# First units and first quad reordered across the engines, in a fused retention and two-layer MLP kernel

**Profiler page.** One profiled execution on the slowest core, in us unless ns is written; L12 is line 12 of the kernel. 1 busy time (PEld: TensorE's weight loads), 2 busy tenths in 40 slices (PEclk: granted clock), 3 DMA queues, 4 the chain that ended last, 5 costly groups with the idle time before them and its releaser, 6 DMA issues.

```text
span 1088.2 us, 14491 instructions
## 1 busy us (share of the span) xinstructions
PE 1074.1 (99%) x5574; PEld 886.9 (82%) x5574; DVE 677.5 (62%) x1029; ACT 517.3 (48%) x846; POOL 226.1 (21%) x270
## 2 busy tenths in 40 slices
PE   7999999999999999999999999999999999999998
PEld 5778888887888888788887888888888888888887
DVE  4877674566666455666656766636766636766632
ACT  5687763236665323665664544444332344332332
POOL 4777722300000230000150677400000000000000
PEclk9999999999999999999999999999999999999999
DMA  9445553433332442432253633650422350422111
GB/s 343 155 184 213 211 201 130 146 117 136 136 111 98 160 146 87 156 111 99 81 194 91 269 133 146 223 184 1 173 92 113 136 184 1 162 103 113 68 39 39
DMA packets 44596, 149.12 MB, mean 137 GB/s; under 512 B 4720, under 2 KB 5104, under 8 KB 42480
## 3 DMA queue, kind: packets, MB, share of 16 engines
q1 hardware_dynamic: 44528, 148.20, 38.2%
HBM read 106.24 MB, written 41.94 MB: 136 GB/s over the span
## 4 chain that ended last, share of the span: by engine, by line
PE 91%; DVE 3%; ACT 3%; SPq 1%; issue 1%; DMA 1%; POOL 0%; DVEq 0%; ACTq 0%
PE bank L526 13%; PE bank L528 13%; PE bank L530 13%; PE bank L559 8%; PE bank L560 8%; PE bank L561 8%; PE bank L555 8%; PE bank L556 8%; PE bank L557 8%; PE bank L432 2%; PE bank L459 2%; PE bank L455 1%; PE bank L477 1%; DMA raw<-in_w1u 1%; ACT work L1054 1%
## 5 line engine op out<-in xcount | busy, mean ns | idle before, releaser
L526 PE MATMUL bank<-x_hi,tw 128*128 128x512 f32 x672 | 262.1, 390 | 2.7 <-ACT work L1027 1.3
L530 PE MATMUL bank<-x_hi,tw 128*128 128x512 f32 x672 | 261.6, 389 | 0.0
L528 PE MATMUL bank<-x_lo,tw 128*128 128x512 f32 x672 | 261.6, 389 | 0.0
L555 PE MATMUL bank<-g_hi,wd_hi 128*128 128x512 f32 x384 | 152.4, 397 | 2.1 <-DVE g_lo L793 2.1
L526 PEld LDWEIGHTS bank<-x_hi,tw 128*128 128x128 f32 x672 | 126.1, 188 | 30.4 <-issue 3.2
L556 PE MATMUL bank<-g_lo,wd_hi 128*128 128x512 f32 x384 | 149.7, 390 | 0.0
L557 PE MATMUL bank<-g_hi,wd_lo 128*128 128x512 f32 x384 | 149.7, 390 | 0.0
L560 PE MATMUL bank<-wd_lo,g_hi 128*128 128x512 f32 x384 | 149.5, 389 | 0.0
L559 PE MATMUL bank<-wd_hi,g_hi 128*128 128x512 f32 x384 | 149.5, 389 | 0.0
L561 PE MATMUL bank<-wd_hi,g_lo 128*128 128x512 f32 x384 | 149.5, 389 | 0.0
L530 PEld LDWEIGHTS bank<-x_hi,tw 128*128 128x128 f32 x672 | 126.2, 188 | 26.2
(11 more groups left out here) (96 smaller groups left out, 1393.9 us busy)
## 6 DMA issues: line engine op xcount, KB each, us to landing
tw<-t_scratch SPq DMA_DIRECT2D x64, 896.0 KB, 6.3
t_scratch<-tw SPq DMA_DIRECT2D x16, 1792.0 KB, 7.5
work<-x_scratch SPq DMA_DIRECT2D x24, 256.0 KB, 3.5
raw<-in_w1u SPq DMA_DIRECT2D x16, 256.0 KB, 3.2
wd_raw<-in_w1d SPq DMA_DIRECT2D x8, 512.0 KB, 8.7
q_sb<-in_q_t SPq DMA_DIRECT2D x16, 256.0 KB, 2.7
k_sb<-in_k_t SPq DMA_DIRECT2D x16, 256.0 KB, 3.7
v_sb<-in_v_n SPq DMA_DIRECT2D x16, 256.0 KB, 3.0
```

Of the source, the lines that this page charges most:

```text
L526: nc.tensor.matmul(to[:, :], w[:, kt, 0, i, :], x_hi[:, i, kt, :], start=opens, stop=False, skip_group_check=True)
L528: nc.tensor.matmul(to[:, :], w[:, kt, 0, i, :], x_lo[:, i, kt, :], start=False, stop=False, skip_group_check=True)
L530: last = nc.tensor.matmul(to[:, :], w[:, kt, 1, i, :], x_hi[:, i, kt, :], start=False, stop=kt == 1, skip_group_check=True)
L555: nc.tensor.matmul(to[i][:, :], wd_hi[:, f, cols], g_hi[:, slot, :], start=opens, stop=False)
```

**Old kernel.**

| | us |
|---|---|
| measured, median of 3 | 1090.5 (1090.4 to 1090.51) |
| the profiled execution | 1089.99, its span 1088.2 |
| TensorE matmuls busy in the span | 1074.1 (99%) |
| VectorE / ScalarE / GpSimd busy | 677.5 / 517.3 / 226.1 |
| TensorE in 0 to 5 us | 3.19 of 5.00 |
| share of the chain that ended last: TensorE / DVE / ACT | 91% / 3% / 3% |
| one conversion of an up-weights item (line 1005) / of a pair of down weights (line 1013) on ACT | 0.94 / 1.04 |
| last two rows copied on DVE (line 924), together | 1.37 |

**Task.**

```python
# retention, B=4, H=8, S=768, D=64
for t in range(S):
    state = gamma * state + einsum('bhd,bhe->bhde', k[:, :, t], v[:, :, t])
    y[:, :, t] = scale * einsum('bhd,bhde->bhe', q[:, :, t], state)
x = y.transpose(0, 2, 1, 3).reshape(B * S, H * D)      # 3072 x 512
h = x @ w_in;  x = (h * cos(h)) @ w_out                # 512 -> 2048 -> 512
h = x @ w_in2                                          # second layer
g = where(h >= 1, h, where(h <= -1, 0, (h + 1) ** 2 / 4))
out = g @ w_out2
```

**Patch.** On TensorE the outer products of a prologue unit come right behind its outputs, ahead of the scores of unit u + 2; the warm-up reads another tile. The load of the first weights moves behind q and k of unit 6 (loads of v 5 and kn 5 come after it). POOL scales q of units 3 to 6, then sums one weight item, scales q 7, and sums the next; its two x3 differences come together ahead of their low parts. ACT converts the first weights later, copies the state of unit 0 earlier, and makes the copy of P1 behind p6, p5 and p3's first high part; the conversions of the fourth item and of the first down weights move into the first quad. On DVE the second mask, the sums of unit 7 and the state update of unit 7 come earlier, and in a first quad (q = 0) of every span the sums H21 and H12 come ahead of a low part and a gate. The down weights of layer 2's first pair are made one stage later and each half is released by itself. Scores of a later span's first unit wait for two fewer rows. The last row is copied in two halves, which go out on two queues.

```diff
...
 LAST_OF = {half: max(n for n, item in enumerate(DOWN) if item[0] == half) for half in (1, 2)}
+HALVES = [slice(0, D // 2), slice(D // 2, D)]
 ROWS_2 = [QUADS - 2, FT - 2, QUADS - 1, FT - 1]
...
                 for i in range(4):
-                    if s == SPANS - 1 and half == 2 and i >= 2:
-                        sp.wait_ge(last_rows_done, i - 1)
-                    else:
-                        sp.wait_ge((rows1_done, rows2_done)[half - 1], 4 * s + i + 1)
+                    sp.wait_ge((rows1_done, rows2_done)[half - 1], 4 * s + i + 1)
                     tile = work[:, X21 + i, :] if half == 1 else late[:, ROWS_2[i], :]
...
                 load_k(u)
+                if u == 6:
+                    load_weights(0)
                 load_v(u - 1)
                 load_kn(u - 1)
-                if u == 5:
-                    load_weights(0)
             load_v(AHEAD - 1)
...
                         load_wd(1, q)
-            store_rows(SPANS - 1, 2)
+            s, chunk = SPANS - 1, C - 1
+            for i in range(3):
+                if i == 1:
+                    sp.wait_ge(last_rows_done, 1)
+                else:
+                    sp.wait_ge(rows2_done, 4 * s + (1 if i == 0 else 2))
+                sp.dma_start(out_rows[i, chunk], late[:, ROWS_2[i], :]).then_inc(rows2_out[i], 16)
+            sp.wait_ge(last_rows_done, 2)
+            sp.dma_start(out_rows[3, chunk][:, HALVES[0]], late[:, ROWS_2[3], HALVES[0]]).then_inc(rows2_out[3], 16)
             for i in range(4):
                 sp.wait_ge(rows1_out[i], 16 * SPANS)
-                sp.wait_ge(rows2_out[i], 16 * SPANS)
+                sp.wait_ge(rows2_out[i], 16 * (SPANS if i < 3 else SPANS + 1))
 
...
                     if u % AHEAD == 0:
-                        pe.wait_ge(rows1_done, 4 * (u // AHEAD))
+                        pe.wait_ge(rows1_done, 4 * (u // AHEAD) - 2)
                     else:
...
                 if s % PAIRS == 0 and half == 1:
-                    pe.wait_ge(wdlo_done, QUADS * layer + f % QUADS + 1)
+                    pe.wait_ge(wdlo_done, 2 * (QUADS * layer + f % QUADS) + (1 if f < QUADS else 2))
                 if opens and half == 1 and s == 0:
...
                 for _ in range(count):
-                    nc.tensor.matmul(banks[7][:, :], state[:, 1, 0, :], state[:, 1, :, :].rearrange("p b t -> p (b t)"),
+                    nc.tensor.matmul(banks[7][:, :], state[:, 0, 0, :], state[:, 0, :, :].rearrange("p b t -> p (b t)"),
                                      start=True, stop=True)
 
-            pe.wait_ge(zeroed, 2)
+            pe.wait_ge(zeroed, 1)
             warm_up(WARM_UP)
...
                 outputs(u)
+                outer(u)
                 scores(u + 2)
-                outer(u)
             outputs(AHEAD - 2)
...
                     split_low(s, "p4", kt)
+                    if s == 0:
+                        x_sum(s, "s2", 1)
+                        x_sum(s, "s1", 1)
                     if s:
...
                         gate_low(s - 1, *lows.pop(0))
-                    x_sum(s, "s2", kt)
-                    x_sum(s, "s1", kt)
                     if s:
+                        x_sum(s, "s2", kt)
+                        x_sum(s, "s1", kt)
                         x3_sum(s, kt)
...
                     finish(s, q - 1)
+                if s == 0 and q == 0:
+                    update_state(AHEAD - 1)
+                    angle(s, q, 0)
                 sum_u2(s, q)
...
                     sum_u3(s, q)
-                angle(s, q, 0)
+                if s or q:
+                    angle(s, q, 0)
                 if q:
...
                     gate(s, q, 0)
-                if s == 0 and q == 0:
-                    update_state(AHEAD - 1)
                 sum_h22(s, q)
...
                     gate(s, q, 0)
+                    sum_h21(s, q)
                     gate_low(s, 1, q)
...
                     gate_low(s, 1, q)
-                gate(s, q, 1)
-                sum_h21(s, q)
-                sum_h12(s, q)
+                    gate(s, q, 1)
+                    sum_h21(s, q)
+                    sum_h12(s, q)
+                else:
+                    sum_h12(s, q)
+                    gate(s, q, 1)
 
...
             mask(0)
+            mask(1)
             dve.wait_ge(table_rest, 16)
             scale_q(2)
-            mask(1)
             for u in range(AHEAD):
...
                                 split_low(s + 1, name, kt)
-            for i in (2, 3):
-                dve.wait_ge(rows_ready, i + 1)
-                nc.vector.tensor_copy(late[:, ROWS_2[i], :], up_banks(SPANS - 1)[i][:, :]).then_inc(last_rows_done, 1)
+            dve.wait_ge(rows_ready, 2)
+            nc.vector.tensor_copy(late[:, ROWS_2[1], :], up_banks(SPANS - 1)[1][:, :]).then_inc(last_rows_done, 1)
+            dve.wait_ge(rows_ready, 4)
+            for part in HALVES:
+                nc.vector.tensor_copy(late[:, ROWS_2[3], part], up_banks(SPANS - 1)[3][:, part]).then_inc(last_rows_done, 1)
 
...
                     split_high(s, "p4", kt)
+                    split_high(s, "p6", kt)
+                    split_high(s, "p5", kt)
                     if i == 7 and s == 0:
                         split_high(s, "p3", 0)
-                    split_high(s, "p6", kt)
-                    if i == 7 and s == 0:
                         copy_p1(0, 0)
-                    split_high(s, "p5", kt)
-                    if i == 7 and s == 0:
                         split_high(s, "p3", 1)
...
             def rows_second(s):
-                if s < SPANS - 1:
-                    act.wait_ge(down_done, ND * (s + 1))
-                for i in range(4 if s < SPANS - 1 else 2):
-                    if s == SPANS - 1:
-                        act.wait_ge(rows_ready, i + 1)
+                act.wait_ge(down_done, ND * (s + 1))
+                for i in range(4):
                     nc.scalar.activation(late[:, ROWS_2[i], :], up_banks(s)[i][:, :], ACT.Copy).then_inc(rows2_done, 1)
+
+            def last_rows():
+                for i in (0, 2):
+                    act.wait_ge(rows_ready, i + 1)
+                    nc.scalar.activation(late[:, ROWS_2[i], :], up_banks(SPANS - 1)[i][:, :], ACT.Copy).then_inc(rows2_done, 1)
+                act.wait_ge(last_rows_done, 3)
+                act.dma_start(out_rows[3, C - 1][:, HALVES[1]], late[:, ROWS_2[3], HALVES[1]]).then_inc(rows2_out[3], 16)
 
...
                     rows_second(s - 1)
+                if q == 0 and s == PAIRS:
+                    wd_high(1, 0)
                 if q:
...
                 turns(s, q, 0)
+                if s == 0 and q == 0:
+                    t_high(3)
                 curve(s, q, 0)
+                if s == 0 and q == 0:
+                    wd_high(0, 0)
                 if more:
...
                 operands(0, u)
+                if u == 0:
+                    copy_state(u)
                 if u < 6:
                     scale_k(u + 1)
-                if u < KT:
+                if 0 < u < KT:
                     copy_state(u)
+                if u == 4:
+                    t_high(0)
                 if u == 5:
+                    t_high(1)
                     scale_k(7)
-                if u in (3, 4, 5):
-                    t_high(u - 3)
-            t_high(3)
-            wd_high(0, 0)
+            t_high(2)
             for s in range(SPANS):
...
                                 t_high(weight_item(QUADS * PAIRS + 1, n - 1))
-                            if n == 3:
-                                wd_high(1, 0)
-            rows_second(SPANS - 1)
+            last_rows()
 
...
                 for f in (q, q + QUADS):
-                    last = nc.gpsimd.tensor_tensor(wd_lo[:, f, :], wd_raw[:, f, :], wd_hi[:, f, :].bitcast(F32), ALU.subtract)
-                last.then_inc(wdlo_done, 1)
+                    nc.gpsimd.tensor_tensor(wd_lo[:, f, :], wd_raw[:, f, :], wd_hi[:, f, :].bitcast(F32),
+                                            ALU.subtract).then_inc(wdlo_done, 1)
 
...
                 nc.gpsimd.tensor_tensor(x, x, work[:, SUM2 + kt, :], ALU.subtract).then_inc(x3_summed, 1)
+
+            def first_x3_low(kt):
+                x = work[:, X12 + kt, :]
                 pool.wait_ge(x3hi_done, kt + 1)
...
             pool.wait_ge(table_rest, 16)
-            for u in range(3, 6):
+            for u in range(3, AHEAD - 1):
                 scale_q(u)
             t_sums(0)
+            scale_q(AHEAD - 1)
             t_sums(1)
-            scale_q(6)
-            scale_q(7)
             t_low(0)
...
             t_sums(3)
-            t_low(2)
             first_x3(0)
             first_x3(1)
+            first_x3_low(0)
+            first_x3_low(1)
+            t_low(2)
             t_low(3)
...
                     n = QUADS * s + q + 1
+                    if q == 0 and s == PAIRS:
+                        wd_low(1, 0)
                     if made(s) and 0 < q < QUADS - 1:
...
```

(1 more changed line is left out.)

**Forecast.** Around the change TensorE was not the bound: it idled for POOL's late scaling of q 6, then trailed ACT and DVE to about 68 us. Terms 4.2 - 1.0 + 1.1 = 4.3 us, taken as 4.1, gave 1086.4 us, range 1084.7 to 1088.8.

**Effect.** About level: a run takes 0.33% less time than it did.

The changed kernel took 1087.38 us (median of 7, 1087.06 to 1087.5) beside 1090.51 us for the kernel before: a ratio of 0.9967 with an interval of 0.9956 to 0.9977, 3.1 us less by the medians. Its profiled execution took 1087.41 us with a span of 1085.6 us, 2.6 us less than the span before.

A forecast was written before the change was run, and what follows sets the result against it.

The forecast's parts named there:

- The 2.48 us gap before the scores of unit 6 and the 1.7 us of low clock close: Prologue, TensorE: q 6 loaded ahead of the weights and scaled before them closes gap and low clock, 4.2 us.
- The wait for the copy of P1 grows from 1.3 to about 2.3 us: First quad: ACT copies P1 behind POOL's first x3 difference, so TensorE's wait grows, minus 1.0 us.
- ACT "now" copies P1 behind POOL's x3 difference: First quad, ACT: the copy of P1 now follows that difference; given as reason for the wait growing to about 2.3 us.
- the x3 difference "little earlier than before": POOL: one scaling of 1.27 us now between two weight sums, so the first x3 difference comes little earlier.
- The wait of 1.1 us for H22 goes: First quad: TensorE's wait for DVE's sum goes because state update and other sums stand earlier, 1.1 us.
- What the start wins is kept behind 68 us: After about 68 us TensorE is nearly gapless, so the start's gain is kept; no separate size.
- The later moves lie where TensorE does not wait: Later moves, such as layer 2's down weights, lie where TensorE does not wait; no gain booked.
- The last row's copy in halves is worth 0.2 us at most: End of kernel: splitting the last row's copy gains at most 0.2 us.
- The slower case of 1092.5 us: Start: P1 wait brings 1.7 us low clock, 2.48 us gap stays, about 2 us ACT conversions on path; slower 0.05.

**Why the prediction was right in its number and wrong in its sum.**

The forecast was 1086.4 us, range 1084.7 to 1088.8, faster; 1087.38 us was measured. The main cause of the measured gain is not the one forecast. It is three short waits of TensorE for g_lo (the low part of the activation's output, made on DVE) far behind the prologue. They stood idle for 0.40, 0.42 and 1.24 us and cost 2.85 us from matmul start to matmul start. Two moves took them away: DVE's sums H21 and H12 earlier in the first quads of spans 1 and 2 (alone: 1089.56 us beside 1091.06 us, ratio 0.9984), and the first down weights of layer 2 converted one stage later (alone: 1089.69 us, ratio 0.9986). The reordered prologue alone gave 1091.0 us beside 1090.83, ratio 1.0000. That the time fell in the range is luck: about 4 us forecast at the start did not come, and about 3 us forecast nowhere did.

- **The 2.48 us gap before the scores of unit 6 and the 1.7 us of low clock close, 4.2 us in all: right.** TensorE reached the first product at 33.72 us instead of 38.35, 4.63 us sooner.
- **The wait for the copy of P1 grows from 1.3 to about 2.3 us: this is the step that failed.** It grew from 1.26 to 5.03 us, and the granted clock fell to 0.50 with it, so that products three and four took 5.26 us instead of 2.7. That is 3.8 and 2.5 us, 6.3 us where 1.0 was forecast. The prediction named the low clock only in its rival. It also said that ACT "now" copies P1 behind POOL's x3 difference: it did so before, too, and with ACT's old order and the new prologue the wait was 4.62 us. What was new is that TensorE arrived 4.6 us sooner while the copy ended only 0.9 us sooner. POOL's first x3 difference even ended later, at 40.5 us instead of 39.6. POOL had begun its low parts of the weights 1.75 us later (28.92 against 27.17 us), 0.86 us of it idle for the load of q 7, and three of its later weight sums took 0.90 to 0.97 us instead of the usual 0.46, beside DVE's low parts. The prediction itself had the x3 difference "little earlier than before"; from that alone the wait had to take nearly the whole lead.
- **The wait of 1.1 us for H22 goes: right**, it is in no row of the trace after, and it stays (1.12 us) with the new prologue alone. With all terms the start is about even: TensorE enters the second quad at 51.25 us against 50.91.
- **What the start wins is kept behind 68 us: right as a rule, with nothing to keep.** TensorE is 0.31 us behind there.
- **The later moves lie where TensorE does not wait: wrong, and the page of the kernel before said so.** Its group of down matmuls (line 555) has 2.1 us of idle time released by DVE's g_lo, in three waits. The prediction called that stretch nearly gapless. With layer 2's conversion put back alone into the changed kernel, a wait of 1.2 us returned and the time was 1089.01 us (ratio 0.9982).
- **The last row's copy in halves is worth 0.2 us at most: not contradicted.** With only the new copies and stores of the last rows the kernel gave a ratio of 0.9996 with an interval of 0.9987 to 1.0004; from the start of the last matmul to the end it is 3.63 us before and 3.72 us after.
- **The slower case of 1092.5 us** does not follow from its terms: a gap that stays, 1.7 us more of low clock and 2 us of conversions on the path add up to 1094.2 us from 1090.5. Its first term, the low clock brought back by the wait for P1, is what happened.

The lead in the prologue can be had in part. With P1 copied ahead of p3's high part on ACT and the sums U2, U3 and H22 ahead of the first angle (DVE's step of the cosine's argument, which waits for ACT), the kernel took 1085.03 us (ratio to the kernel before 0.9947, 0.9932 to 0.9962); copying P1 first without the other only moved the wait to U2 (3.31 us), 1087.98 us. With 18 filler matmuls that keep the clock up while P1 is late it took 1086.39 us. That the low clock costs time of its own is shown by that last run, about 1 us by its span (1084.6 against 1085.6 us), though its interval and that of the changed kernel overlap a little. The rest of the give-back is put down to the lateness of P1 and U2 themselves; that part is argued, not measured. The orders of the first quad by themselves, without the earlier prologue, made the kernel 2.1 us slower (ratio 1.0019): part of it is DVE running against POOL, four low parts in 6.56 us, for one of which TensorE waited 1.41 us. How much of the 2.1 us is that collision and how much the angle ahead of the sums was not separated.

**What to carry to other kernels.**

Before booking a gain at an early gap, look at the next wait on the same engine and ask what ends it: if its end does not move, it takes the whole lead, and TensorE may pay again in clock. Small waits in a long, nearly full stretch are worth looking for: here three of them, 2.1 us of idle time and 2.85 us from start to start, made up nearly the whole of the span's gain of 2.6 us, while a prologue rework gave nothing by itself. When an in-order engine makes a value that TensorE needs, put nothing in front of it that waits for a third engine.

**What the runs showed of the hardware.**

DVE and POOL slow each other where DVE reads two operands from SBUF while POOL reads from it. DVE's low part with two SBUF operands takes 0.68 us alone and 1.64 us on average (6.56 / 4) beside POOL's 128x512 operations; g_lo takes 0.68 or 0.69 us alone and up to 1.76; the angle of H22 from work, 0.68 alone, took 1.78. POOL's 128x128 sums went from 0.46 to 0.90 or 0.91 us. Sums with one operand in PSUM stayed at 0.69 us in the same stretches. The one that starts second is the one that is held up. In the changed kernel DVE's low part at 30.07 us, begun 0.09 us before POOL's next operation, took 0.68 us, and POOL's, of 384 columns, took 1.46 us where the same one took 1.01 us undisturbed in the kernel before. The Trainium skill (SBUF — State Buffer, "Who interferes with whom") says that a DVE instruction with two SBUF inputs contends with a GpSimd instruction that reads SBUF, that the shared ports are an exclusive lock, and that issue order decides who blocks. The traces agree (0.68 us for the one ahead, 1.76 us for the one behind), and they show it for scalar_tensor_tensor as well.

The clock is at one of two levels: matmuls of 512 columns start 0.43 us apart at the granted 0.50 and 0.23 us apart at 1.00. It fell in or just behind TensorE's waits of 2.48, 3.31, 3.63, 4.62 and 5.03 us, and stayed at 1.00 behind waits of 1.26 us and, with POOL's x3 earlier, 2.06 us. The length of a single wait does not tell it all: with the copy of P1 and the sums U2, U3 and H22 moved to the front it read 0.92 and 0.65 in the two stretches of 4 us from 46 us on, around waits of 0.67 and 1.57 us:

```profile
46.00:50.00 4.00, 2.07 (x7) 1.34 (x8) 3.83 (x5) 2.15 (x4) 4.00 (x4) 0.92 0.52 195
50.00:54.00 4.00, 4.00 (x13) 3.21 (x12) 2.91 (x5) 3.71 (x7) 4.00 (x4) 0.65 1.07 387
```

Matmuls whose product nobody uses held the clock at 1.00 across the same late copy: 18 of 512 columns, where the wait without them was 5.03 us.
